# Values one step earlier in the band attention, and the first query weight split on ScalarE and VectorE

### Which function is being tuned?

```python
# 1 attention, 8 heads of 64: a band of 96 keys and 8 global keys, with a distance bias
scores = scale * q @ k.T + bias;  scores = where(is_global | is_local, scores, -1e9)
x = softmax(scores) @ v
# 2 four attention experts on x, the best two of each token are kept
q, k, v = x @ wq[e], x @ wk[e], x @ wv[e]
ye = softmax(causal(scale * q @ k.T)) @ v @ wo[e];   out += gate[e] * ye
# 3 mixing and an MLP
u = x + (x.T @ U @ V).T
return u + relu(u @ w_ch1) @ w_ch2
```

### Which lines change?

The products with the values of a duo are issued one step earlier, in step d for duo d-3. The upper and lower halves of the attention's output follow in the step after, so the attention has 27 steps for TensorE and not 28, and the lower columns of the first query projection share a step with the upper columns of the key projection. The first wk is loaded right after the identity, ahead of the first values and of the second pair, and GpSimd splits it before its loop. The first wq is loaded later and split at step 24, whole, by ScalarE (hi) and VectorE (lo). GpSimd's loop has no splits left. Numbers of the weight pieces shift accordingly.

```diff
-                for d in range(N_DUO + 4):
+                for d in range(N_DUO + 3):
                     for of_q, cols in first.get(d, ()):
                         project_first(of_q, cols)
                     if d < N_DUO:
                         scores(2 * d)
                         scores(2 * d + 1)
-                    if d >= 4:
-                        values(d - 4)
+                    if d >= 3:
+                        values(d - 3)
                     if 2 <= d < N_DUO + 2:
                         transposes(2 * d - 4)
                         transposes(2 * d - 3)
...
-            first = {N_DUO: [(0, LO)], N_DUO + 1: [(0, HI)], N_DUO + 2: [(1, LO)], N_DUO + 3: [(1, HI)]}
+            first = {N_DUO: [(0, LO)], N_DUO + 1: [(0, HI), (1, LO)], N_DUO + 2: [(1, HI)]}
...
-                    pe.wait_ge(wl_done, WQ_0 if of_q else WK_0)
+                    pe.wait_ge(*((wq_lo, 1) if of_q else (wl_done, WK_0)))
...
             load_keys(0)
             sp.dma_start(ident[:, :], t["ident"]).then_inc(ident_in, 16)
+            load_qk("wk", qk_first, 0, 0, wk_in)
             load_values(0)
             load_keys(1)
             load_values(1)
...
                     if p == 3:
-                        load_first_weights()
-                    elif p == 5:
                         load_constants()
-                load_late_weights()
+                    elif p == 4:
+                        load_late_weights()
...
+            for n in range(WK_0):
+                split_weight(n)
             with pool.If(is_narrow(pool)):
                 for d in range(N_DUO + 1):
                     if 1 <= d <= N_DUO:
                         divide(d - 1)
-                    if d in SPLIT_AT:
-                        split_weight(SPLIT_AT[d])
...
+            def split_wq_hi():
+
+                act.wait_ge(wq_in, 16)
+                act.activation(wqk_h[:, :, 0:P], wq_raw, ACT.Copy).then_inc(wq_hi, 1)
+
...
-                for d in range(N_DUO + 5):
+                for d in range(N_DUO + 4):
                     if 3 <= d < N_DUO + 3 and by_act(2 * (d - 3)):
                         evac(2 * (d - 3))
-                    if d >= 5:
-                        x_hi(d - 5)
+                    if d >= 4:
+                        x_hi(d - 4)
+                    if d == N_DUO:
+                        split_wq_hi()
...
+            def split_wq_lo():
+
+                dve.wait_ge(wq_hi, 1)
+                dve.tensor_tensor(wqk_l[:, :, 0:P], wq_raw, wqk_h[:, :, 0:P].bitcast(F32), ALU.subtract).then_inc(wq_lo, 1)
...
-                    if d >= 5:
-                        x_lo(d - 5)
+                    if d >= 4:
+                        x_lo(d - 4)
                     if d == N_DUO:
+                        split_wq_lo()
+                    elif d == N_DUO + 1:
                         mix_hi()
```

More of the change, by code:

```diff
@@ L75 @@
 VMIX_BEHIND = 2
-WO_BEHIND = {0: (12, 13), 1: (14, 15), VMIX_BEHIND: (16,)}
-WK_0, WQ_0, WV, WQK_1, WO, VMIX = 2, 4, 8, 12, 16, 17
-SPLIT_AT = {13: 0, 16: 1, 19: 2, 22: 3}
+WO_BEHIND = {0: (10, 11), 1: (12, 13), VMIX_BEHIND: (14,)}
+WK_0, WV, WQK_1, WO, VMIX = 2, 6, 10, 14, 15
 AHEAD = 3
@@ L280, in mixed_part @@
             return lambda x: x[:, :, HI], ps_fill.rearrange("p (c n) -> p c n", c=EP)
+        wq_raw = wraw[:, 0, 0:KT * 256].rearrange("p (k n) -> p k n", k=KT)[:, :, P:2 * P]
         def by_unit(x):
@@ L310, in build @@
         woT_done, woT_hi, woT_lo = sem("woT_done"), sem("woT_hi"), sem("woT_lo")
+        wq_hi, wq_lo = sem("wq_hi"), sem("wq_lo")
         w1_in = [sem("w1_in0"), sem("w1_in1")]
@@ L384, in load_wv, with load_late_weights @@
                 sp.dma_start(dst[:, :, 256:260], t["w_gate"]).then_inc(wv_in, 16)
-            def load_first_weights():
-                load_qk("wk", qk_first, 0, 0, wk_in)
+            def load_late_weights():
                 load_qk("wq", qk_first, P, 0, wq_in)
                 load_wv()
-            def load_late_weights():
                 load_qk("wk", qk_raw, 0, 1, wqk_in)
@@ L457, in load_w1 @@
                 if j == 0:
-                    sp.wait_ge(wl_done, WQ_0)
+                    sp.wait_ge(wl_done, WK_0)
+                    sp.wait_ge(wq_lo, 1)
                 elif j == 1:
@@ L495, in lo_of @@
                 return pool.tensor_tensor(lo, raw, hi.bitcast(F32), ALU.subtract)
-            rqk = wraw[:, 0, 0:KT * 256].rearrange("p (k n) -> p k n", k=KT)
+            rk = wraw[:, 0, 0:KT * 256].rearrange("p (k n) -> p k n", k=KT)
             rv = wraw[:, 1, 0:KT * 260].rearrange("p (k n) -> p k n", k=KT)
@@ L507, in split_weight @@
             def split_weight(n):
[L509 to L514, removed]
+                if n < WK_0:
+                    pool.wait_ge(wk_in, 16)
+                    k = slice(2 * n, 2 * n + 2)
+                    split(n, rk[:, k, 0:P], qk_h[:, k, 1, 0:P], qk_l[:, k, 1, 0:P])
                 elif n < WV:
-                    k = n - WQ_0
+                    k = n - WK_0
                     pool.wait_ge(wv_in, 32)
@@ L553, in _ @@
                         divide(d - 1)
-                    if d in SPLIT_AT:
-                        split_weight(SPLIT_AT[d])
                 pool.wait_ge(norm_done, 2 * N_UNIT)
             with pool.Else():
-                for n in range(WQ_0):
-                    split_weight(n)
-            for n in range(WQ_0, WQK_1):
+                pool.drain()
+            for n in range(WK_0, WQK_1):
                 split_weight(n)
```

### What does the profiler show before the change?

How to read it: one execution, slowest core, us unless ns; L and a number is a source line. 1 busy time by engine, 2 the same in 40 slices (tenths; PEclk the granted TensorE clock), 3 DMA queues, 4 the chain that set the end, 5 groups by cost and what they waited for, 6 DMA issues and landing times.

```text
span 457.4 us, 8487 instructions
## 1 busy us (share of the span) xinstructions
PE 443.4 (97%) x3194; PEld 369.3 (81%) x3194; DVE 189.0 (41%) x615; ACT 166.5 (36%) x451; POOL 175.7 (38%) x247
## 2 busy tenths in 40 slices
PE   4999999999999999998999999999998999999997
PEld 3677777886877877767998888888887888888886
DVE  4799997365533624654161122222212122222112
ACT  4898886232643644766230101111111101111102
POOL 0777888806942545866021221122221121122210
PEclk9999999999999999999999999999999999999999
DMA  8898991100020011110111111111111022311003
GB/s 243 247 280 230 232 282 47 49 2 0 13 83 0 1 47 48 46 48 1 47 24 46 25 46 47 46 47 47 35 35 47 3 90 92 93 47 47 24 0 138
DMA packets 29949, 33.47 MB, mean 73 GB/s; under 512 B 9204, under 2 KB 19444, under 8 KB 29908
## 3 DMA queue, kind: packets, MB, share of 16 engines
q1 hardware_dynamic: 29474, 32.40, 24.4%
q10 hardware_dynamic: 434, 0.52, 0.3%
HBM read 29.77 MB, written 3.15 MB: 72 GB/s over the span
## 4 chain that ended last, share of the span: by engine, by line
PE 94%; ACT 1%; DMA 1%; issue 1%; DVE 1%; SPq 0%; POOL 0%; ACTq 0%; DVEq 0%
PE ps_s L1207 27%; PE ps_o L1207 25%; PE ps_t L1207 12%; PE ps_t L1239 5%; PE ps_s L1226 5%; PE ps_o L1259 5%; PE ps_s L1438 5%; PE ps_o L1471 4%; PE ps_t L1454 4%; PE ps_o L1383 1%; DMA kT<-in_k 1%; DVE prob L840 0%; ACT probT L681 0%; PE ps_o L1372 0%; ACT prob L609 0%
## 5 line engine op out<-in xcount | busy, mean ns | idle before, releaser
L495 POOL TENSOR_TENSOR fl<-fraw,fh 128x512 fp32r<-128x512 f32 x32 | 41.4, 1295 | 180.5 <-DVE fh L1151 180.5
L789 ACT ACTIVATE hidh<-ps_o 128x768 fp32r<-128x768 f32 x32 | 26.0, 813 | 178.6 <-PE ps_o L1207 178.6
L609 ACT ACTIVATE prob<-prob,smin 128x256 f32<-128x256 f32 (+3 forms) x144 | 77.7, 541 | 32.7 <-DVE smin L840 32.0
L1190 DVE SCALAR_TENSOR_TENSOR hidl<-ps_o,hidh 128x768 fp32r<-128x768 f32 x32 | 30.7, 958 | 93.2 <-ACT hidh L789 93.2
L545 POOL TENSOR_SCALAR prob<-prob,sinv,one 128x256 f32<-128x256 f32 (+1 forms) x96 | 50.9, 546 | 24.3 <-DVE sinv L871 24.1
L572 POOL TENSOR_SCALAR prob<-prob,sinv,gate 128x128 f32<-128x128 f32 (+5 forms) x48 | 34.5, 728 | 53.2 <-DVE sinv L891 53.1
L1207 PE MATMUL ps_s<-hidl,fh 128*128 128x512 f32 x128 | 50.3, 393 | 0.0
L1207 PE MATMUL ps_s<-hidh,fl 128*128 128x512 f32 x128 | 50.0, 391 | 0.0
L1207 PE MATMUL ps_s<-hidh,fh 128*128 128x512 f32 x128 | 49.9, 390 | 0.0
L1151 DVE CAST fh<-fraw 128x512 fp32r<-128x512 f32 x32 | 14.4, 449 | 69.5 <-PE ps_t L1207 69.5
L1207 PE MATMUL ps_o<-xh,w_late 128*128 128x512 f32 (+1 forms) x160 | 41.9, 334 | 0.0
(11 more groups left out here) (180 smaller groups left out, 979.2 us busy)
## 6 DMA issues: line engine op xcount, KB each, us to landing
fraw<-in_w SPq DMA_DIRECT2D x32, 256.0 KB, 2.7
wraw<-in_w SPq DMA_DIRECT2D x8, 512.0 KB, 3.4
kT<-in_k SPq DMA_DIRECT2D x16, 224.0 KB, 4.2
vN<-in_v SPq DMA_DIRECT2D x8, 384.0 KB, 4.2
out<-prob SPq DMA_DIRECT2D x12, 256.0 KB, 2.7
qT<-in_q SPq DMA_DIRECT2D x7, 384.0 KB, 3.9
vB<-in_v SPq DMA_DIRECT2D x8, 192.0 KB, 4.3
kT<-in_k SPq DMA_DIRECT2D x7, 128.0 KB, 4.0
```

The costliest lines, as they stand in the source:

```text
L495: return pool.tensor_tensor(lo, raw, hi.bitcast(F32), ALU.subtract)
L609: act.activation(prob_s, prob_s, ACT.Exp, bias=smin[:, col:col + 1], scale=-1.0, accum_out=ssum[:, col:col + 1]).then_inc(done, 1)
L789: act.activation(hidh[:, f % 2, :], ps_o[:, 0:S], ACT.Relu).then_inc(hidh_done, 1)
L1190: dve.scalar_tensor_tensor(hidl[:, f % 2, :], ps_o[:, 0:S], 0.0, hidh[:, f % 2, :].bitcast(F32), ALU.max, ALU.subtract).then_inc(hidl_done, 1)
```

### What were the times without the change?

| what | value |
|---|---|
| median of three runs | 459.38 us |
| profiled execution, its span | 459.19 us, 457.4 us |
| TensorE busy over the span | 443.4 us (97%) |
| TensorE busy in 20 to 40, 40 to 60, 60 to 70 us | 20.00, 20.00, 10.00 us |
| TensorE busy in 80 to 85, 85 to 90, 90 to 95, 95 to 100 us | 5.00, 5.00, 4.99, 5.00 us |
| GpSimd cast, subtraction of a wk or wq piece (128x256), mean | 398 ns, 734 ns |
| 16 DMA engines, share in 10 to 20 us, in 20 to 40 us | 1.06, 0.78 |
| granted TensorE clock | 1.00 in every stretch |

### Did it help?

Run time went up by 0.72%.

The changed kernel took 462.69 us (median of 6 runs, 461.73 to 464.15) against 459.31 us for the kernel before in the same rounds (6 runs, 458.60 to 460.38). The ratio is 1.0072 with a 95% interval of 1.0051 to 1.0092, so the change costs about 3.3 us. The profiled execution took 462.32 us, its span is 460.5 us, 3.1 us more than before.

The account below looks back on a forecast made before the run. TensorE was taken to set the pace: 459.4 - 0.3 (drain) + 0.5 (coupling) + 0.3 (wk at the start) - 0.3 (earlier values in the filling) = 459.6 us, range 458.0 to 462.0 us.

Parts of the forecast that it names:

- the size of the coupling: Attention steps: values needing both copies of the step just begun cost 0.02 us a duo, 0.5 us in all.
- the predicted 5.75 us: Two attention steps: scores 0.75, minimum 1.9, copies 1.2, values 0.95, transposes 0.95 us, plus hand-overs, against 5.80 us.
- A stall need not repeat.: Attention loop: a stall shifts TensorE and VectorE against each other and need not recur; 0.5 us in all allowed.
- The prediction's own other case: Attention loop: a stall of 0.1 us in every duo, 462 us; slower by over 0.3% had chance 0.30.
- That the shorter drain frees no idle time: Drain, 76 to 91 us: full of TensorE's work, so one step fewer saves at most one product switch, about 0.3 us.
- The start: Start and pipeline filling: GpSimd's wk pieces before its first scaling lose 0 to 0.5 us; earlier values return 0.3 to 0.5.
- The splits on other engines: Query split on ScalarE and VectorE, an estimated 1.3 us together, falls under the 2.8 us key projection.

### Why was the prediction wrong?

**The main cause.** The values of a duo were issued one step earlier, and so they waited for copies from PSUM that had only just begun. Before, only the transposes, one group later in the step, needed these copies; now the values need them too and stand in the loop with their full 0.9 us. TensorE, VectorE and ScalarE were thereby tied into a loop over two steps (scores, minimum, exponentials or reciprocals, copies, values, transposes, next scores) that is longer than TensorE's work in two steps. The attention's steps went from 2.90 to 3.07 us, which is 3.11 us more over the 18 steps from the fifth on, of about 3.3 us in all. With this shift alone, and the weights as before, the kernel took 463.35 us against 458.89 us (ratio 1.0084); with the whole change less the shift, and the late loads out of the keys' way, it took 459.08 us (ratio 0.9993).

**Step that failed: the size of the coupling.** The prediction named this loop, put it at 5.75 us plus hand-overs against TensorE's 5.80 us, and allowed 0.02 us a step, 0.5 us in all. Measured were 0.17 us a step and 3.1 us. The chain of waits of the changed kernel shows one turn of the loop (start, duration, what; PE is TensorE with values `ps_o`, transposes `ps_t` and scores `ps_s`, DVE is VectorE):

```profile
44.94 0.88 PE ps_o L1270 x12
45.82 1.02 PE ps_t L1250 x8
46.84 1.11 PE ps_s L1237 x8
47.95 0.02 DVE prob L843
...
49.47 0.09 DVE sinv L874
...
49.79 0.24 DVE probT L861
50.02 0.36 issue
50.38 0.69 DVE probT L861
51.08 0.09 issue
51.17 1.09 PE ps_o L1270 x16
```

From one set of values to the one two steps on it is 6.23 us: values 0.88, transposes 1.02, scores 1.11, VectorE's minima and reciprocals 1.84, both copies and the hand-over to TensorE 1.38. Without the values it would be 5.35 us (an estimate from these rows), under TensorE's 5.80 us. Five turns, 44.94 to 75.22 us, take 6.06 us each. This turn is 0.48 us over the predicted 5.75 us, and the terms that grew are the scores (1.11 us for 0.75), the copies with the hand-over (1.38 for 1.2) and the transposes (1.02 for 0.95); minima and values were a little shorter.

The largest single error is the scores. The prediction let VectorE start after 0.75 us of them, three of the four products; the code does ask for three (`dve.wait_ge(s_done, (s | 2) + 1)`). But the products of the two heads run side by side: in this turn the last matmuls of the third and the fourth start at 47.52 and 47.53 us, so the third is not there before the fourth. VectorE is idle for 0.36 us and starts when all four are done. The timeline of another turn shows the same (start, duration; in brackets the idle time before and what ended it):

```profile
59.04 1.13 PE L1237 MATMUL ps_s<-kT,qT 64*128 64x256 f32 x8
...
60.21 0.42 DVE L843 CUSTOM_DVE_ANT_0 prob<-ps_s,bias 128x256 f32<-128x256 f32 x1 [0.36 <-PE ps_s L1237]
```

The hand-over from VectorE's last copy to TensorE's values, which the prediction mentioned and did not price, is 0.09 us. The 0.36 us of "issue" in the chain is no idle time: VectorE's two copies run without a gap there, 1.28 us together.

**What it left out: ScalarE.** In every second duo ScalarE makes one of the two copies, behind four exponentials and, in two of every three steps up to step 8, behind a head's bias. The chain of the changed kernel in its early steps (ACT is ScalarE):

```profile
25.47 0.91 PE ps_s L1237 x8
...
26.79 1.00 ACT prob L604 x5
...
27.98 0.68 ACT prob L604 x3
28.66 0.41 ACT bias L619
29.07 0.49 ACT probT L613
...
29.60 1.09 PE ps_o L1270 x16
```

The values at 29.60 us wait for ScalarE's copy, which waits for exponentials and a bias; from the values at 23.57 us to these it is 6.03 us, again over 5.80. The prediction priced only the steps in which VectorE makes both copies. When the values of each unit waited for that unit's copy alone, the kernel still took 462.13 us (ratio 1.0076). The last eight steps fell from 3.03 to 2.96 us, against 2.90 before: the second copy was about half of the excess there. Over the ten steps ahead of them nothing was won, and late keys took 0.4 us of that.

**"A stall need not repeat."** The prediction hoped that a stall only shifts the engines against each other once. It does repeat, since the loop returns to the same place every two steps. The prediction's own other case, 0.1 us in every duo and 462 us, was near the truth, and it stood at the edge of the range.

**That the shorter drain frees no idle time.** Right. TensorE was busy through it before; the shorter drain gave 0.18 us beyond the values that had been moved out of it, where the prediction had 0.3 us.

**The start.** It gave 0 to 0.5 us for GpSimd's early wk pieces and 0.3 to 0.5 us back for the early values. Their sum, nearly nothing, was about right in the total but not in the way. In the changed kernel GpSimd's first scaling starts at 12.24 us, right after VectorE's reciprocal and not behind the split, and the scores of step 3 start at 14.64 us against 14.70 before: in this trace the early split cost nothing. The filling is 0.26 us longer, all of it between steps 3 and 5, and in that stretch of the traced run the clock was lower for about 3 us. So nothing shows that the early values gave anything back.

**The splits on other engines.** Right that they fall under other work: with them, the values at their old step and the late loads issued last, the kernel took 459.08 us against 458.89 us.

**What it did not see: the order of the loads.** The late weights now stand ahead of a pair's keys in the queue. With the values at their old step the kernel took 461.17 us (ratio 1.0032), and in the traced execution, its slowest, TensorE stops for 3 us at one step. In the change as a whole it costs little or nothing, because TensorE reaches this step late in any case: with the loads moved last the changed kernel took 461.96 us (ratio 1.0064, against 1.0072 with them in place), a difference inside the intervals. So two faults lie in the change, and the first hides the second.

**Left open.** Which of the two copies costs how much of the loop was not separated, and no run shortened one part of the loop (the minima, say) to see the steps follow; that the loop and its sum set the pace is read from the chain of waits. Nor is it shown why the order with the values behind the transposes is slower still (464.23 us): the trace names the waits (the transposes for ScalarE's copy and for GpSimd), but no run took one of them away.

The granted clock does not explain the loss. In the changed kernel's profiled run it was 0.50, the lower of the two levels of 1.2 and 2.4 GHz, in 16 to 18 us (0.83 over 10 to 20 us), after TensorE had been idle for 0.78 and 0.22 us between 12.1 and 13.7 us; it was 1.00, the upper level, in every stretch where the steps are slow. The traced run with only the values shifted had 1.00 throughout 10 to 80 us, and steps of 3.11 us.

### What carries over to other kernels?

Before a product is moved nearer to what feeds it, follow the whole loop through all engines, with every copy's own engine and what stands ahead of it there, with the last of the inputs that each step waits for, and with the hand-overs (0.09 us here from VectorE to TensorE). A group of matmuls that came to stand between a copy and the next scores lengthened the loop here by its whole time, 0.9 us in two steps, of which 0.5 us were slack. Here the sum came within 1% of the bounding engine's work, and the stall came in every turn; do not count on one shift. TensorE never waited because of the slack of one pipeline step, and giving that step up for a shorter drain paid 0.2 us once and cost 0.17 us a step. A load put ahead of others in a queue is judged by what then lands late behind it, and an experiment that takes away one fault can show a second one that the first had hidden.

### What did the runs show of the hardware?

In the run with the new way of the weights and the values at their old step, the issue of a load on SyncE's queue takes 0.35 to 0.7 us as a rule, but 1.35 to 1.69 us for four of the six late weight loads. In the changed kernel three of these four took 0.63 us and one 1.47 us, and in the kernel before one load of the mixing weights took 2.67 us, so the long issues come and go; what makes them is not shown. The six loads together held the queue for 7.6 us and delayed the issue of the pair's loads by 4.0 us. The key load behind them landed after 7.17 us, where the median of the same form in the kernel before was 5.1 us. The Trainium skill says, on the page "DMA: Bandwidth & Descriptors", section "Issuing engines are not separate DMA queues", that issuing from several engines saves only the time that the sequencer takes to initiate the DMA, usually small beside the transfer. Here each issue was short beside its transfer too (1.7 us at most against 4.9 us or more to landing), but six in one queue were not small in sum. Whether a second issuing engine would have helped was not tried.

Products of two heads issued one behind the other, each on its own 64 partitions, ran side by side in the changed kernel: the records of their last matmuls start at 47.522 and 47.528 us. VectorE's wait for three of four such products was met no sooner than a wait for all four would have been; its first minimum started at 47.94 us, with the end of the last product at 47.90 us.
